# Another SBUF layout for the tiles that TensorE streams: 256-byte row starts replaced by packed and offset rows

**Profile.** The page is one execution under the profiler, slowest core; times in us unless marked ns, Lnnn a source line. Parts: engine busy times, 40 slices in busy tenths (PEclk is TensorE's granted clock), DMA queues, the critical chain, the costliest instruction groups (busy, mean ns, idle before and its releaser), DMA issues.

```text
span 1789.0 us, 25084 instructions
## 1 busy us (share of the span) xinstructions
PE 1721.2 (96%) x10480; PEld 1572.3 (88%) x10480; DVE 875.8 (49%) x1745; ACT 543.4 (30%) x1141; POOL 160.5 (9%) x136
## 2 busy tenths in 40 slices
PE   4999999999999999999999999999999999899998
PEld 4999999999999999999999888778877888788887
DVE  6585675766856758567644232323232333232222
ACT  3433333333333333333335222212221222122221
POOL 4710011001100110011016000000000000000000
PEclk8999999999999999999999999999999999899999
DMA  5411012011111021101024000100100010101000
GB/s 172 150 58 64 22 32 77 26 40 52 39 64 39 14 77 35 69 14 40 14 84 149 31 21 27 41 8 1 47 18 31 1 47 1 48 0 48 1 24 24
DMA packets 47635, 78.25 MB, mean 44 GB/s; under 512 B 3488, under 2 KB 19872, under 8 KB 47520
## 3 DMA queue, kind: packets, MB, share of 16 engines
q1 hardware_dynamic: 47520, 76.56, 13.1%
HBM read 57.67 MB, written 18.87 MB: 43 GB/s over the span
## 4 chain that ended last, share of the span: by engine, by line
PE 87%; DVE 8%; ACT 2%; issue 1%; DMA 1%; POOL 0%; SPq 0%; DVEq 0%
PE acc_ps L496 41%; PE h_ps L487 30%; PE att_ps L487 6%; PE score_ps L487 5%; PE score_ps L511 2%; DVE v_sum L857 1%; PE score_ps L531 1%; DVE bent L815 1%; DVE g_lo L808 1%; PE att_ps L523 1%; DVE v_tail L879 1%; DVE h_ps L821 1%; DVE prob L893 1%; DVE row_sum L900 1%; DVE row_max L885 1%
## 5 line engine op out<-in xcount | busy, mean ns | idle before, releaser
L496 PE MATMUL acc_ps<-g_hi,wout_hi 128*128 128x288 f32 (+1 forms) x1600 | 538.1, 336 | 12.4 <-issue 6.4
L496 PE MATMUL acc_ps<-g_hi,wout_lo 128*128 128x288 f32 (+1 forms) x1600 | 527.0, 329 | 9.8 <-issue 9.8
L496 PE MATMUL acc_ps<-g_lo,wout_hi 128*128 128x288 f32 (+1 forms) x1600 | 526.4, 329 | 0.0
L487 PE MATMUL h_ps<-x_hi,win_hi 128*128 128x288 f32 (+1 forms) x1312 | 420.2, 320 | 17.5 <-DVE g_lo L808 14.0
L487 PE MATMUL h_ps<-x_lo,win_hi 128*128 128x288 f32 (+1 forms) x1312 | 413.2, 315 | 0.0
L487 PE MATMUL h_ps<-x_hi,win_lo 128*128 128x288 f32 (+1 forms) x1312 | 413.2, 315 | 0.0
L496 PEld LDWEIGHTS acc_ps<-g_hi,wout_hi 128*128 128x128 f32 x1600 | 301.2, 188 | 50.1 <-issue 18.2
L496 PEld LDWEIGHTS acc_ps<-g_lo,wout_hi 128*128 128x128 f32 x1600 | 301.4, 188 | 22.6
L496 PEld LDWEIGHTS acc_ps<-g_hi,wout_lo 128*128 128x128 f32 x1600 | 301.2, 188 | 22.7
L487 PEld LDWEIGHTS h_ps<-x_hi,win_hi 128*128 128x128 f32 x1312 | 246.2, 188 | 34.2 <-DVE g_lo L808 17.6
L487 PEld LDWEIGHTS h_ps<-x_lo,win_hi 128*128 128x128 f32 x1312 | 246.4, 188 | 11.1
(11 more groups left out here) (121 smaller groups left out, 1728.2 us busy)
## 6 DMA issues: line engine op xcount, KB each, us to landing
stage<-kT SPq DMA_DIRECT2D x16, 576.0 KB, 5.8
q_sb<-qT SPq DMA_DIRECT2D x16, 576.0 KB, 3.9
x2T_scratch<-prob SPq DMA_DIRECT2D x16, 576.0 KB, 3.4
x_lo<-x2T_scratch SPq DMA_DIRECT2D x9, 1024.0 KB, 7.0
yT<-out_sb SPq DMA_DIRECT2D x9, 1024.0 KB, 5.0
stage<-v SPq DMA_DIRECT2D x8, 1024.0 KB, 8.7
stage<-w_in SPq DMA_DIRECT2D x8, 1024.0 KB, 5.1
stage<-w_out SPq DMA_DIRECT2D x8, 1024.0 KB, 5.4
```

The lines of the kernel that those rows point to most:

```text
L487: last = nc.tensor.matmul(h_bank(j, layer)[:, 0:WIDTH[layer]], w[:, c, j * P:(j + 1) * P], x[:, c, 0:WIDTH[layer]], start=(c == 0 and i == ...
L496: last = nc.tensor.matmul(acc_ps[:, m, 0:WIDTH[layer]], w[:, j, m * P:(m + 1) * P], g[:, j % GRING, 0:WIDTH[layer]], start=(j == 0 and i = ...
```

**Timings so far.**

- median of 3 runs: 1788.91 us
- the profiled execution: 1790.92 us, span 1789.0 us
- PE busy: 1721.2 us (96%), 10480 matmuls
- PEld busy: 1572.3 us (88%)
- DVE / ACT / POOL busy: 875.8 / 543.4 / 160.5 us
- chain that ended last: PE 87%, DVE 8%, ACT 2%, issue 1%, DMA 1%
- granted TensorE clock, mean: 0.99

**Task.**

```python
# q, k, v: [8 batches, 8 heads, 576, 64]; w_in: [512, 2048]; w_out: [2048, 512], one pair per layer
k_p = k.reshape(B, H, 72, 8, D).mean(axis=3)
v_p = v.reshape(B, H, 72, 8, D).mean(axis=3)
attn = softmax(q @ k_p.T / sqrt(64))          # denominator + 1e-9
x = (attn @ v_p), heads side by side          # [4608 tokens, 512]
h = x @ w_in1
g = where(h >= 1, h, where(h <= -1, 0, (h + 1) ** 2 / 4))
x = g @ w_out1
h = x @ w_in2
return (h - tanh(h)) @ w_out2
```

**Modification.** Only places in SBUF change; the instructions, their shapes and their waits stay. In layer 1 the streamed rows are packed at 288 words, the arena's parts are no longer rounded up to 64 words, and the arena is declared behind six small tiles (178 words together) and not before them. Layer 1 has its own `g_hi` and `g_lo`, now in the arena; layer 2 has `g2_hi` and `g2_lo` outside it. The streamed rows of layer 2 lie at a pitch of 528 words.

```diff
-TP = 320
-LINE = 64
+PITCH2 = T2 + 16
...
-X_AT = KRAW + VRAW + (-(KRAW + VRAW)) % LINE
-BENT_AT = X_AT + 4 * KT * TP
-ATT_AT = BENT_AT + 2 * T + (-(BENT_AT + 2 * T)) % LINE
+X_AT = KRAW + VRAW
+G_AT = X_AT + 4 * KT * T
+BENT_AT = G_AT + 2 * GRING * T
+ATT_AT = BENT_AT + 2 * T
 KD_AT = ATT_AT + PAIRS * T
 VS_AT = KD_AT + PAIRS * 2 * KEYS
-PT_AT = VS_AT + VTILES * DH + (-(VS_AT + VTILES * DH)) % LINE
-V_AT = PT_AT + 2 * PRING * TP
-TAILT_AT = V_AT + 3 * PAIRS * P
-TAIL_AT = TAILT_AT + 2 * TP
-PROB_AT = TAIL_AT + CHUNKS * 2 * PAIRS * TAIL
+V_AT = VS_AT + VTILES * DH
+PT_AT = V_AT + 3 * PAIRS * P
+TAIL_AT = PT_AT + 2 * PRING * T
+TAILT_AT = TAIL_AT + CHUNKS * 2 * PAIRS * TAIL
+PROB_AT = TAILT_AT + 2 * T
...
-BENT2_AT = ATT_AT + 2 * KT * T2
+BENT2_AT = ATT_AT + 2 * KT * PITCH2
...
-        g_hi = sb("g_hi", [P, GRING, T2], F32R)
-        g_lo = sb("g_lo", [P, GRING, T2], F32R)
-        arena = sb("arena", [P, ARENA])
-        base = nc.lookup_mloc(arena.name).addr
+        g2_hi = sb("g2_hi", [P, GRING, PITCH2], F32R)
+        g2_lo = sb("g2_lo", [P, GRING, PITCH2], F32R)
         row_max = sb("row_max", [P, CHUNKS, GROUPS, HG])
...
         own_tail = sb("own_tail", [P, 2, 2, 2])
 
+        arena = sb("arena", [P, ARENA])
+        base = nc.lookup_mloc(arena.name).addr
...
-        x_hi = at("x_hi", X_AT, [P, 2, KT, TP], F32R)
-        x_lo = at("x_lo", X_AT + 2 * KT * TP, [P, 2, KT, TP], F32R)
+        x_hi = at("x_hi", X_AT, [P, 2, KT, T], F32R)
+        x_lo = at("x_lo", X_AT + 2 * KT * T, [P, 2, KT, T], F32R)
+        g_hi = at("g_hi", G_AT, [P, GRING, T], F32R)
+        g_lo = at("g_lo", G_AT + GRING * T, [P, GRING, T], F32R)
...
-        probT_hi = at("probT_hi", PT_AT, [P, PRING, TP], F32R)
-        probT_lo = at("probT_lo", PT_AT + PRING * TP, [P, PRING, TP], F32R)
+        probT_hi = at("probT_hi", PT_AT, [P, PRING, T], F32R)
+        probT_lo = at("probT_lo", PT_AT + PRING * T, [P, PRING, T], F32R)
...
-        tailT = at("tailT", TAILT_AT, [P, 2, TP], F32R)
+        tailT = at("tailT", TAILT_AT, [P, 2, T], F32R)
...
-        x2_hi = [at("x2_hi_0", ATT_AT, [P, KT, T2], F32R), at("x2_hi_1", X_AT, [P, KT, T2], F32R)]
-        x2_lo = [at("x2_lo_0", ATT_AT + KT * T2, [P, KT, T2], F32R), at("x2_lo_1", X_AT + KT * T2, [P, KT, T2], F32R)]
+        x2_hi = [at("x2_hi_0", ATT_AT, [P, KT, PITCH2], F32R), at("x2_hi_1", X_AT, [P, KT, PITCH2], F32R)]
+        x2_lo = [at("x2_lo_0", ATT_AT + KT * PITCH2, [P, KT, PITCH2], F32R), at("x2_lo_1", X_AT + KT * PITCH2, [P, KT, PITCH2], F32R)]
...
-                ops = [(wout_hi, g_hi), (wout_hi, g_lo), (wout_lo, g_hi)]
+                gh, gl = (g_hi, g_lo) if layer == 1 else (g2_hi, g2_lo)
+                ops = [(wout_hi, gh), (wout_hi, gl), (wout_lo, gh)]
```

More of the change, by code:

```diff
@@ L82 @@
 HI_HI, HI_LO, LO_HI = [0, 1], [2, 3], [3, 2]
-X_AT = KRAW + VRAW + (-(KRAW + VRAW)) % LINE
-BENT_AT = X_AT + 4 * KT * TP
-ATT_AT = BENT_AT + 2 * T + (-(BENT_AT + 2 * T)) % LINE
+X_AT = KRAW + VRAW
+G_AT = X_AT + 4 * KT * T
+BENT_AT = G_AT + 2 * GRING * T
+ATT_AT = BENT_AT + 2 * T
 KD_AT = ATT_AT + PAIRS * T
 VS_AT = KD_AT + PAIRS * 2 * KEYS
-PT_AT = VS_AT + VTILES * DH + (-(VS_AT + VTILES * DH)) % LINE
-V_AT = PT_AT + 2 * PRING * TP
-TAILT_AT = V_AT + 3 * PAIRS * P
-TAIL_AT = TAILT_AT + 2 * TP
-PROB_AT = TAIL_AT + CHUNKS * 2 * PAIRS * TAIL
+V_AT = VS_AT + VTILES * DH
[3 more added lines that the diff above has]
+PROB_AT = TAILT_AT + 2 * T
 ARENA = PROB_AT + CHUNKS * HEADS * KEYS
-BENT2_AT = ATT_AT + 2 * KT * T2
+BENT2_AT = ATT_AT + 2 * KT * PITCH2
 OUT2_AT = BENT2_AT + 2 * T2
-assert OUT2_AT + KT * T2 <= ARENA and 2 * KT * T2 <= 4 * KT * TP
+assert OUT2_AT + KT * T2 <= ARENA and 2 * KT * PITCH2 <= 4 * KT * T
 SCORE_SCALE = 1.0 / (DH ** 0.5) / POOL
@@ L530, in mix @@
                 for i, (w, x) in enumerate([(v_hi, probT_hi), (v_hi, probT_lo), (v_lo, probT_hi)]):
-                    nc.tensor.matmul(bank[:, 0:T], w[:, p, :], x[:, p % PRING, 0:T], start=(i == 0), stop=False)
-                nc.tensor.matmul(bank[:, 0:T], v_tail[:, p, :], tailT[:, p // 2, 0:T], start=False,
+                    nc.tensor.matmul(bank[:, 0:T], w[:, p, :], x[:, p % PRING, :], start=(i == 0), stop=False)
+                nc.tensor.matmul(bank[:, 0:T], v_tail[:, p, :], tailT[:, p // 2, :], start=False,
                                  stop=True).then_inc(mixed, 1)
@@ L680, in round_gate @@
                 if layer == 1:
-                    nc.scalar.copy(g_hi[:, j % GRING, 0:T], h_bank(j, 1)[:, 0:T]).then_inc(g_hi_done, 1)
+                    nc.scalar.copy(g_hi[:, j % GRING, :], h_bank(j, 1)[:, 0:T]).then_inc(g_hi_done, 1)
                 else:
-                    nc.scalar.copy(g_hi[:, j % GRING, 0:T2], h_bank(j, 2)[:, 0:T2]).then_inc(g_hi_done, 1)
+                    nc.scalar.copy(g2_hi[:, j % GRING, 0:T2], h_bank(j, 2)[:, 0:T2]).then_inc(g_hi_done, 1)
             def round_w(layer, i):
@@ L704, in round_turn @@
                 if i == TAIL_TURN:
-                    nc.scalar.copy(tailT[:, :, 0:T], bank[:, 0:T].unsqueeze(1).to_broadcast([P, 2, T])).then_inc(turn_hi_done, 1)
+                    nc.scalar.copy(tailT[:], bank[:, 0:T].unsqueeze(1).to_broadcast([P, 2, T])).then_inc(turn_hi_done, 1)
                 else:
-                    nc.scalar.copy(probT_hi[:, pair_of(i) % PRING, 0:T], bank[:, 0:T]).then_inc(turn_hi_done, 1)
+                    nc.scalar.copy(probT_hi[:, pair_of(i) % PRING, :], bank[:, 0:T]).then_inc(turn_hi_done, 1)
             def round_x1(n, p, par, bank):
                 act.wait_ge(mixed, PAIRS * n + p + 1)
-                nc.scalar.mul(x_hi[:, par, p, 0:T], bank[:, 0:T], V_SCALE).then_inc(x1_hi_done, 1)
+                nc.scalar.mul(x_hi[:, par, p, :], bank[:, 0:T], V_SCALE).then_inc(x1_hi_done, 1)
             def round_v(b):
@@ L804, in split_gate @@
                 if layer == 2:
-                    nc.vector.tensor_tensor(g_lo[:, j % GRING, 0:T2], h_bank(j, 2)[:, 0:T2],
-                                            g_hi[:, j % GRING, 0:T2].bitcast(F32), ALU.subtract).then_inc(g_split, 1)
+                    nc.vector.tensor_tensor(g2_lo[:, j % GRING, 0:T2], h_bank(j, 2)[:, 0:T2],
+                                            g2_hi[:, j % GRING, 0:T2].bitcast(F32), ALU.subtract).then_inc(g_split, 1)
                     return
-                nc.vector.tensor_tensor(g_lo[:, j % GRING, 0:T], h_bank(j, 1)[:, 0:T], g_hi[:, j % GRING, 0:T].bitcast(F32),
+                nc.vector.tensor_tensor(g_lo[:, j % GRING, :], h_bank(j, 1)[:, 0:T], g_hi[:, j % GRING, :].bitcast(F32),
                                         ALU.subtract).then_inc(g_split, 1)
@@ L917, in split_turn @@
                         dst = slice(LO_HI[half] * GROUP, (LO_HI[half] + 1) * GROUP)
-                        last = nc.vector.tensor_tensor(tailT[dst, half, 0:T], bank[src, 0:T],
-                                                       tailT[src, half, 0:T].bitcast(F32), ALU.subtract)
+                        last = nc.vector.tensor_tensor(tailT[dst, half, :], bank[src, 0:T],
+                                                       tailT[src, half, :].bitcast(F32), ALU.subtract)
                     last.then_inc(turn_split, 1)
@@ L922, in split_turn @@
                     slot = pair_of(i) % PRING
-                    nc.vector.tensor_tensor(probT_lo[:, slot, 0:T], bank[:, 0:T], probT_hi[:, slot, 0:T].bitcast(F32),
+                    nc.vector.tensor_tensor(probT_lo[:, slot, :], bank[:, 0:T], probT_hi[:, slot, :].bitcast(F32),
                                             ALU.subtract).then_inc(turn_split, 1)
@@ L928, in split_x1 @@
                 dve.wait_ge(x1_hi_done, PAIRS * n + p + 1)
-                nc.vector.scalar_tensor_tensor(out=x_lo[:, par, p, 0:T], in0=bank[:, 0:T], scalar=V_SCALE,
-                                               in1=x_hi[:, par, p, 0:T].bitcast(F32), op0=ALU.mult,
+                nc.vector.scalar_tensor_tensor(out=x_lo[:, par, p, :], in0=bank[:, 0:T], scalar=V_SCALE,
+                                               in1=x_hi[:, par, p, :].bitcast(F32), op0=ALU.mult,
                                                op1=ALU.subtract).then_inc(x1_split, 1)
```

**Effect.** Change in run time: +1.3%.

The changed kernel takes 1812.94 us (median of 4 runs, 1811.37 to 1814.03) where the kernel before took 1789.43 us beside it (4 runs, 1788.77 to 1790.92): a ratio of 1.0131, 95% interval 1.0115 to 1.0146. It is slower, by 23.5 us. The profiled execution of the changed kernel took 1808.79 us, span 1806.9 us; that is 17.9 us longer than the span of the profiled execution before.

A forecast was written before the change was run, and what follows sets the result against it. The prediction took TensorE, its matmuls nearly end to end in both layers, to bound the kernel. With 0 us removed and 0 to a few us added, it forecast 1790 us, between 1774 and 1812.

The forecast's parts named there:

- Where the change acts: Both layers: only TensorE's time to stream a row from its new place or, off the path, VectorE's and ScalarE's speed.
- rows offset by multiples of 64 bytes should cost the same, and the 528-word pitch should change nothing: Streamed rows: drawn from score matmuls, 283 to 286 ns at four places within 256 bytes, and `bent` writes; no effect expected.
- The sum: Whole kernel: 0 us removed, 0 to a few us added.
- The other row: VectorE writes `k_diag` and `bent`, whose rows lie 1152 bytes apart, in 444 to 450 ns; read as speaking against any effect.
- The way to slower: Layer 1: starts inside a line cost 4 ns on each of 6144 matmuls, giving 1814 us; chance of slower 0.35.
- The way to faster: Layer 2: offset rows keep apart what collides, 4 ns off 3456 matmuls, giving 1775 us; chance of faster 0.22.

**Why the prediction was wrong.**

**The cause.** The kernel is slower since the change takes the streamed rows off the place, modulo 256 bytes, at which the weight rows start. TensorE loads the next weights (188 ns) while it streams a row. With both at the same place modulo 256 a matmul of 512 columns takes 226.7 ns from start to start; with the streamed rows 192 bytes off it takes 233.3 ns, whichever of the two was moved. Moving only the streamed rows by 192 bytes of padding made the kernel 1816.2 us; moving the weights by the same padding too gave 1789.6 us again, at the same addresses of the streamed rows. Over the whole kernel the longer distances between the matmuls' starts come to 22.6 us, beside 23.5 us between the medians: in layer 2 10.4 us where rows of x are streamed (`first_product`) and 6.9 us where rows of g are (`second_product`), in layer 1 5.3 us.

**Where the change acts: right.** The prediction said that TensorE bounds both layers and that the change could act only through the time it needs to stream a row. The waits did not grow (13.1 us for the gate's lower part, 14.0 before; 57.7 and 62.2 us in all), and the other engines kept their speed (VectorE's write of `g_lo` 456 ns before and after).

**The step that failed: "rows offset by multiples of 64 bytes should cost the same, and the 528-word pitch should change nothing".** The sum put the pitch and the offsets at nothing for this reason. The step was taken from the score matmuls, which stream `k_diag` from four places within 256 bytes and all take 283 to 286 ns. The observation was true, and more than the prediction drew from it: these rows also lie 0, 64, 128 and 192 bytes off the weights that their own matmuls use (`q_sb`), and the median distance between starts is 122 to 123 ns at each of the four. What failed is carrying it over. They are matmuls of another kind, plain float32 of 144 columns, and the two large products are float32r of 288 and 512 columns. Why the first kind does not feel the offset was not tested. The pitch of 528 words alone, with every row on a multiple of 64 bytes, made the kernel 1811.8 us, 22.6 us more and nearly all that the whole change costs. The other row, VectorE's writes of `bent`, told of an engine that the question was not about.

**The way to slower: near in time by luck, wrong in cause and place.** The prediction gave 1814 us to the case that a start inside a 64-byte line costs 4 ns on each of the 6144 matmuls of layer 1, and then ended its range at 1812 us, below its own rival. The time came out at 1812.9 us, but layer 1 lost 0.9 ns a matmul, 5.3 us, and layer 2, which that case left alone, lost 17.3 us. Starts inside a 64-byte line are not needed for the loss, as the run with the pitch alone shows, and they are not enough for it: in the changed kernel every row of layer 1 starts 32 bytes past a multiple of 64, and the slots of g that are 96 bytes off the weights' place take 131.7 and 131.8 ns, as before the change, while those 224 bytes off take 133.3. The arena moved behind the small tiles, alone, cost 19 us; its rows too start 32 bytes past a multiple of 64, 224 bytes off the weights, and in layer 2 they take 233.5 ns, 0.2 more than rows on a multiple of 64 that are 192 bytes off.

**The way to faster: the reverse of what happens.** It supposed that something collides in the old layout and that offset rows keep apart, 4 ns off each matmul of layer 2. There, with weights and rows at equal places, a matmul takes 226.7 ns, and no offset tried was faster.

**The parts do not add.** The arena's order alone costs 19 us, the pitch alone 23, the packing of layer 1 alone 8, all three 23.5 us. Once a row of x is off the weights' place, a second shift has nothing left to take: in layer 2 its matmuls go from 226.8 to 233.5 ns by the first, 233.0 by the second and 232.8 by both.

What stays open is the mechanism inside. That the load of the next weights and the streaming of the row get in each other's way when their places modulo 256 differ fits all six runs; but no matmul here goes without a weight load of its own (10480 of each), so it is argued and not shown that the loss would go with the load. Nor do the runs explain why the pace lasts into the rows behind, or why rows that change their offset every three matmuls are as slow, 233.0 ns, as rows that stay 192 bytes off. The Trainium skill, in "SBUF — State Buffer", under "A bandwidth-pool intuition that's wrong (but worth ruling out)", gives TensorE a second, independent read port for weight loads beside the one for the moving operand. Two reads that are independent in full would not be expected to make the pace depend on where one lies against the other; the runs, with 226.7 against 233.3 ns for the same streamed addresses, differ from that, and the measurement decides.

**What to carry to other kernels.**

Where TensorE streams one row after another with a weight load beside each, print the SBUF addresses of the weights and of the streamed rows and compare them modulo 256; padding of a few dozen words, pitches that are no multiple of 256 bytes, or the mere order of declarations cost this kernel 0.4 to 1.5%. To learn whether a layout costs, read the distance between starts slot by slot of a ring in the timeline, for the matmuls that bound the kernel, and don't take the answer from matmuls of another type or engine. And a change of layout that costs in the one place should be tried with the weights moved along, before an alignment rule is made of it.

**What the runs showed of the hardware.**

- Offset of the streamed rows from the weights modulo 256 bytes, and ns from start to start (float32r): at 512 columns 226.7 at 0, 233.3 at 192 and 233.5 at 224, with all rows of x there. At 64 and 128 only steps of g can be read, the first matmuls of each still under the pace of x: 229.5 and 232.5 with the pitch alone, 229.3 and 231.1 in the changed kernel. At 288 columns 131.7 at 0, 131.6 at 64, 131.7 at 96, 133.4 at 128, 133.2 at 192, 133.3 at 224. The shorter rows lose less, 1.6 against 6.6 ns, and nothing at 64 and 96. A start 32 bytes past a multiple of 64 costs nothing by itself: the rows at 96 bytes have one.
- The period is no more than 256 bytes: in the kernel before, the rows of x of layer 2 lie 256 bytes off the weights' place modulo 512 in every other block and at it in the rest, and both take 226.7 to 226.9 ns.
- Matmuls of plain float32 with 144 columns (the scores) keep 122 to 123 ns from start to start at offsets of 0, 64, 128 and 192 bytes from their own weights.
- The pace outlasts the row that sets it: behind rows of x at 224 bytes, g at offset 0 needs about five matmuls to come back from 232 to 226.7 ns.
- Even at offset 0 a matmul of 512 columns takes 226.7 ns, 13 ns above 512 columns at 2.4 GHz. The Trainium skill ("TensorE: Matmul & The Clock Gate", "Wait — 56ns, not 53.3ns?") gives about 2.5 ns above the columns, measured as 215.7 ns at 512. These float32r matmuls, each with a weight load, do not agree with it: no layout tried here came below 226.7 ns.
